# Local attention values turned two blocks of one head at a time, with heads in natural order and weight blocks loaded whole

## The edit

The local scores are laid out head by head with the two blocks of a head beside each other, where before two heads of a block were beside each other. A transpose therefore puts block 0 of a head on partitions 0 to 63 and block 1 on partitions 64 to 127, and `vwin` holds a block's keys in one half of the partitions with all four heads in a row of 256 values. The 16 value matmuls of a local unit now come in two sets of eight, one for each block, each reading a single half of the partitions; the first set stands ahead of the transposes, the second behind them. Heads keep their natural order in `xT`, so weight blocks and the RMS gains no longer have to be reordered on loading: each block is one DMA of 128 KB and not two of 64 KB.

```diff
-        vwin[0] = sb("vwin0", [128, NBLK, 2, 2 * D], stack=att)
+        vwin[0] = sb("vwin0", [128, NL, 2, GC], stack=att)
...
             def load_v(b, u0, u1, done):
                 for i in range(NB * u0, NB * u1):
-                    r0 = QB * i - HALO
+                    r0 = QB * i - HALO - KW * (i % NB)
                     for a, e in v_rows(i):
-                        for s in range(2):
-                            c = D * head0(b) + 2 * D * s
-                            src = v_d[batch0(b):batch0(b) + 2, a:e, c:c + 2 * D]
-                            sp.dma_start(vwin[b % 2][KW * s + a - r0:KW * s + e - r0, i, :, :],
-                                         src.rearrange("x r n -> r x n")).then_inc(done, 16)
+                        src = v_d[batch0(b):batch0(b) + 2, a:e, D * head0(b):D * head0(b) + GC]
+                        sp.dma_start(vwin[b % 2][a - r0:e - r0, i // NB, :, :],
+                                     src.rearrange("x r n -> r x n")).then_inc(done, 16)
...
-                def fetch(dst, src, g, done):
-                    for r in range(2):
-                        rows = slice(64 * r, 64 * r + 64)
-                        if w < NU1:
-                            part = src.rearrange("(m d) (g r f) -> g r d m f", m=2, g=2, r=2)[g, r]
-                            sp.dma_start(dst[rows, :].rearrange("d (m f) -> d m f", m=2), part).then_inc(done, 16)
-                        else:
-                            sp.dma_start(dst[rows, :], src[rows, BLK * g:BLK * g + BLK]).then_inc(done, 16)
-
                 if w >= 1:
                     low_ready(sp, w - 1, 5)
-                fetch(stage, second, 1, w_in[3][s])
+                sp.dma_start(stage[:, :], second[:, BLK:2 * BLK]).then_inc(w_in[3][s], 16)
                 block_free(sp, w, 0)
-                fetch(wraw[:, s, 0, 1, :], first, 0, w_in[0][s])
+                sp.dma_start(wraw[:, s, 0, 1, :], first[:, 0:BLK]).then_inc(w_in[0][s], 16)
...
-                    for j in range(NB):
-                        for m in range(2):
-                            for x in range(2):
-                                c = QB * (NB * (2 * x + m) + j)
-                                t = column(j, m, 0) + KW * x
-                                for rows in halves:
-                                    last = mm(output_bank(g)[rows, c:c + QB],
-                                              vwin[b % 2][rows, NB * i + j, x, D * m:D * m + D],
-                                              probT[rows, n % 2, t:t + QB],
-                                              start=True, stop=True, skip_group_check=True)
...
+                else:
+
+                    pe.wait_ge(pj_done, n + 1)
+                for a in range(NH):
+                    for x in range(2):
+                        t = column(a, 0) + KW * x
+                        c = QB * (NB * (2 * x + a // 2) + j)
+                        last = mm(output_bank(g)[halves[a % 2], c:c + QB],
+                                  vwin[b % 2][halves[j], i, x, D * a:D * a + D],
+                                  probT[halves[j], n % 2, t:t + QB],
+                                  start=True, stop=True, skip_group_check=True)
+                last.then_inc((pj_done, pv_done)[j], 1)
...
             for g in range(G_ALL):
                 qk(g)
+                old = g - LAG_V
+                if old >= 0 and local(old):
+                    local_values(old, 0)
                 if g >= LAG_T:
                     transposes(g - LAG_T)
-                if g >= LAG_V:
-                    values(g - LAG_V)
+                if old >= 0 and local(old):
+                    local_values(old, 1)
+                if old >= 0 and not local(old):
+                    down_values(old)
```

More of the change, by code:

```diff
@@ L165, in fused_kernel @@
         kd = sb("kd", [128, NH, SD], stack=att)
-        vwin[1] = sb("vwin1", [128, NBLK, 2, 2 * D], stack=att)
+        vwin[1] = sb("vwin1", [128, NL, 2, GC], stack=att)
         vd = sb("vd", [HK, 2, 2, GC], stack=att)
@@ L270, in fused_kernel @@
         qk_done, pv_done = sem("qk_done"), sem("pv_done")
+        pj_done = sem("pj_done")
         t_done = sem("t_done")
@@ L420, in v_loads, with column @@
         def v_loads(u0, u1):
[L421 to L428, removed]
+            return sum(len(v_rows(i)) for i in range(NB * u0, NB * u1))
+        def column(a, j):
+            return KW * (NB * a + j)
         def down(g):
@@ L478, in load_w @@
                 s = w % 2
-                def fetch(dst, src, g, done):
-                    for r in range(2):
-                        rows = slice(64 * r, 64 * r + 64)
-                        if w < NU1:
-                            part = src.rearrange("(m d) (g r f) -> g r d m f", m=2, g=2, r=2)[g, r]
-                            sp.dma_start(dst[rows, :].rearrange("d (m f) -> d m f", m=2), part).then_inc(done, 16)
-                        else:
-                            sp.dma_start(dst[rows, :], src[rows, BLK * g:BLK * g + BLK]).then_inc(done, 16)
                 if w >= 1:
                     low_ready(sp, w - 1, 5)
-                fetch(stage, second, 1, w_in[3][s])
+                sp.dma_start(stage[:, :], second[:, BLK:2 * BLK]).then_inc(w_in[3][s], 16)
                 block_free(sp, w, 0)
-                fetch(wraw[:, s, 0, 1, :], first, 0, w_in[0][s])
+                sp.dma_start(wraw[:, s, 0, 1, :], first[:, 0:BLK]).then_inc(w_in[0][s], 16)
                 block_free(sp, w, 2)
-                fetch(wraw[:, s, 2, 1, :], first, 1, w_in[1][s])
+                sp.dma_start(wraw[:, s, 2, 1, :], first[:, BLK:2 * BLK]).then_inc(w_in[1][s], 16)
                 block_free(sp, w, 3)
-                fetch(wraw[:, s, 3, 1, :], second, 0, w_in[2][s])
+                sp.dma_start(wraw[:, s, 3, 1, :], second[:, 0:BLK]).then_inc(w_in[2][s], 16)
             def load_wo(n):
@@ L540, in _ @@
                 if b == 1:
-                    for r in range(2):
-                        for m in range(2):
-                            sp.dma_start(gvec[64 * r:64 * r + 64, m:KT:2],
-                                         rms_d[64 * m:64 * m + 64, r:KT:2],
-                                         allow_slow_non_contiguous=True).then_inc(misc_in, 16)
+                    sp.dma_start(gvec[:, :], rms_d).then_inc(misc_in, 16)
                     load_w(0)
@@ L611, in combine @@
             def combine(w, n):
-                s, count = w % 2, 32 * (w // 2 + 1)
+                s, count = w % 2, 16 * (w // 2 + 1)
                 block = [wraw[:, s, p, 1, :] for p in range(NP)]
@@ L966, in _ @@
                 nc.vector.memset(vwin[x][:, 0, :, :], 0.0).then_inc(zeroed, 1)
-                nc.vector.memset(vwin[x][:, NBLK - 1, :, :], 0.0).then_inc(zeroed, 1)
+                nc.vector.memset(vwin[x][:, NL - 1, :, :], 0.0).then_inc(zeroed, 1)
                 nc.vector.memset(qs[x][:, :, S:], 0.0)
@@ L1024, in sum_four @@
                     ready(dve, qk_done, NU * b)
-                h = slice(n // 2, NH, 2)
+                h = slice(n // 2 * 2, n // 2 * 2 + 2)
                 if n % 2 == 0:
@@ L1108, in normalise_first @@
                 if n == 0:
-                    dve.wait_ge(misc_in, 64)
+                    dve.wait_ge(misc_in, 16)
                 x = xT[:, k, HC * h:HC * h + HC]
@@ L1406, in qk @@
                     for rows in halves:
-                        mm(bank[rows, :].rearrange("p (j a b) -> p j a b", j=NB, a=NH), identb[rows, rows],
-                           mask[rows, which:which + NB, None, :].broadcast_to((64, NB, NH, KW)), start=True,
+                        mm(bank[rows, :].rearrange("p (a j b) -> p a j b", a=NH, j=NB), identb[rows, rows],
+                           mask[rows, None, which:which + NB, :].broadcast_to((64, NH, NB, KW)), start=True,
                            stop=False, skip_group_check=True)
-                    for j in range(NB):
[L1411 to L1414, removed]
-                                for rows in halves:
-                                    last = mm(bank[rows, c:c + KW], q[rows, a, t:t + KW], k[rows, a, t:t + KW],
-                                              start=False, stop=True, skip_group_check=True)
+                    for a in range(NH):
+                        for j in range(NB):
+                            t, c = QB * (NB * i + j), column(a, j)
+                            for rows in halves:
+                                last = mm(bank[rows, c:c + KW], q[rows, a, t:t + KW], k[rows, a, t:t + KW],
+                                          start=False, stop=True, skip_group_check=True)
                 else:
@@ L1422, in qk @@
                             last = mm(bank[halves[h], SD * a:SD * a + SD],
-                                      qd[halves[x], head(p, h), QD * a:QD * a + 64],
-                                      kd[halves[x], head(p, h), :], start=True, stop=True, skip_group_check=True)
```

(29 more changed lines are left out.)

## The program it belongs to

```python
def _attn_ref(q, k, v):              # (4, 8, 576, 64) each
    ...
    out_d = sm_attn(q_d, k_d, v_d)   # q_d, k_d, v_d: means over 4 neighbouring positions
    out_up = np.repeat(out_d, factor, axis=2)
    mask = np.abs(pos[:, None] - pos[None, :]) < factor
    scores = np.where(mask, scale * np.matmul(q, k.transpose(0, 1, 3, 2)), -1000000000.0)
    ...
    return out_up + np.matmul(attn, v)

x = attn_out.transpose(0, 2, 1, 3).reshape(2304, 512)
xn = x / rms * rms_g
x = (silu(xn @ w_gate) * (xn @ w_val)) @ w_out           # w_gate, w_val: 512 x 1536
x = (np.maximum(x @ w_in, 0.0) ** 2) @ moe2_w_out        # w_in: 512 x 2048
```

## Baseline

| | before |
| --- | --- |
| median of three runs | 1030.04 us |
| the profiled execution | 1036.17 us |
| its span | 1034.4 us |
| TensorE matmuls busy | 942.7 us (91%) |
| VectorE / ScalarE / GpSimd busy | 655.1 / 444.1 / 584.4 us |
| products of the layers (L1507), busy / idle before | 511.3 / 50.1 us |
| DMA packets, bytes | 87,563, 64.02 MB |
| weight block loads (`wraw`, `stage`), 64 KB each | 360 + 120 |
| loads of `vwin`, 64 KB each | 64 |

### Profiler output for the unedited kernel

One profiled execution on the slowest core, in us unless ns is written; L12 is line 12 of the kernel. 1 busy time (PEld: TensorE's weight loads), 2 busy tenths in 40 slices (PEclk: granted clock), 3 DMA queues, 4 the chain that ended last, 5 costly groups with the idle time before them and its releaser, 6 DMA issues. The chain is left out here.

```text
span 1034.4 us, 17854 instructions
## 1 busy us (share of the span) xinstructions
PE 942.7 (91%) x6088; PEld 835.3 (81%) x6088; DVE 655.1 (63%) x916; ACT 444.1 (43%) x1067; POOL 584.4 (56%) x611
## 2 busy tenths in 40 slices
PE   6798868999988899988898998999999999999998
PEld 5577657888887888877788887898888998898996
DVE  6578784567777466667444457766786456764553
ACT  3477454544444543435543336542352332532321
POOL 3288356566666666665555567665665454654530
PEclk9887878999999999999999999999999999999999
DMA  8666110222211111111111112222203101031001
GB/s 233 156 191 181 37 36 26 62 62 62 62 42 40 40 40 36 37 36 42 41 42 42 41 38 75 60 74 82 57 26 100 36 28 42 21 101 42 27 16 61
DMA packets 87563, 64.02 MB, mean 62 GB/s; under 512 B 10833, under 2 KB 79281, under 8 KB 87473
## 3 DMA queue, kind: packets, MB, share of 16 engines
q1 hardware_dynamic: 85888, 61.70, 21.3%
q10 hardware_dynamic: 1584, 1.18, 0.4%
HBM read 58.12 MB, written 4.72 MB: 61 GB/s over the span
## 5 line engine op out<-in xcount | busy, mean ns | idle before, releaser
L1507 PE MATMUL bank<-xs,wst 128*128 128x384 f32 x2520 | 511.3, 342 | 50.1 <-ACT gt L824 23.7
L1507 PEld LDWEIGHTS bank<-xs,wst 128*128 128x128 f32 x2520 | 437.3, 189 | 95.5 <-issue 54.9
L637 POOL TENSOR_TENSOR wst<-wraw,wst 128x256 fp32r<-128x256 f32 x240 | 228.6, 972 | 33.7 <-ACT wst L758 30.5
L1562 PE MATMUL bank<-wo,gs 128*128 128x512 f32 x864 | 218.4, 393 | 1.4 <-ACT xT L873 0.8
L758 ACT CAST wst<-wraw 128x256 fp32r<-128x256 f32 x360 | 132.9, 406 | 194.8 <-DMA wraw<-w_dram 130.2
L620 POOL TENSOR_TENSOR wraw<-wraw,stage 128x256 f32<-128x256 f32 x60 | 48.0, 801 | 297.4 <-DMA wraw<-w_dram 297.4
L1537 PE MATMUL bank<-hb,wo 128*128 128x512 f32 x864 | 189.0, 336 | 0.0
L1562 PEld LDWEIGHTS bank<-wo,gs 128*128 128x128 f32 x864 | 160.4, 188 | 29.8 <-DVE gs L1245 1.1
L1537 PEld LDWEIGHTS bank<-hb,wo 128*128 128x128 f32 x864 | 145.6, 188 | 8.3
L1206 DVE TENSOR_TENSOR vt<-u,bank 128x384 f32<-128x384 f32 x120 | 65.9, 549 | 118.0 <-PE bank L1507 117.9
L1145 DVE TENSOR_TENSOR wst<-wraw,wst 128x256 fp32r<-128x256 f32 x120 | 75.6, 630 | 33.7 <-ACT wst L758 33.0
(11 more groups left out here) (109 smaller groups left out, 1007.1 us busy)
## 6 DMA issues: line engine op xcount, KB each, us to landing
wraw<-w_dram SPq DMA_DIRECT2D x360, 64.0 KB, 2.3
stage<-w_dram SPq DMA_DIRECT2D x120, 64.0 KB, 2.3
woraw<-w_dram SPq DMA_DIRECT2D x28, 256.0 KB, 2.9
vquad<-v_dram SPq DMA_DIRECT2D x16, 288.0 KB
out_dram<-xT SPq DMA_DIRECT2D x18, 256.0 KB, 2.5
vwin<-v_dram SPq DMA_DIRECT2D x64, 64.0 KB, 5.0
kp<-k_dram SPq DMA_DIRECT2D x3, 1152.0 KB, 6.0
qs<-q_dram SPq DMA_DIRECT2D x3, 1152.0 KB, 10.8
```

Source lines behind the costliest of these rows:

```text
L637: nc.gpsimd.tensor_tensor(b[:, 1, :], w_source(w, p), b[:, 0, :].bitcast(fp32), ALU.subtract).then_inc(wlp_done, 1)
L1507: last = mm(XY[s % 2][:, 0:HC], wst[:, u % 2, p, pw, 128 * k:128 * k + 128], xs[:, p, px, k, :], start=(p not in CONTINUES and i == 0 and ...
L1562: last = mm(ACC[t][:, :], gs[:, v % 2, m, px, 128 * t:128 * t + 128], wo[:, 2 * j + m, pw, :], start=(j == 0 and n < 18 and i == 0), stop= ...
```

## On the chip

Change in run time: -6.2%.

The kernel after takes 967.92 us (median of four runs, 963.21 to 971.97) against 1029.99 us before; the ratio is 0.9384, interval 0.9326 to 0.9441. That is 62 us less, where 20 us less were forecast.

What follows compares the result with a forecast made beforehand. The prediction took TensorE to bound the kernel, held back in the gated layer by a loop of loads and GpSimd work. Its terms were 1030 - 30 - 4 + 14 = 1010 us, range 990 to 1032.

Steps and rivals of the forecast that it cites:

- The round, as foreseen: Gated layer: the stage, loads and GpSimd loop takes 14.67 us a round, costing TensorE 22.6 and 17.4 us of waits.
- the gain in the gated layer, 30 us: Gated layer: 30 of the 40 us of TensorE's waits for ScalarE and GpSimd would go.
- TensorE's own work per unit: Gated layer: some 13 us a unit, so TensorE becomes the bound when the round could close at about 12.1 us.
- The price of an issue: Gated layer loads: four issues at about 0.64 us take 2.5 us, so the round could close 2.5 us earlier.
- 14 us for the value matmuls: Attention: less overlap makes value matmuls one and a half times as dear, 640 x 22 ns, all on TensorE, which hardly waits.
- 4 us for the start: Start of the kernel: fewer, longer packets and fewer issues of the value loads save an estimated 4 us.
- The forecast's way to slower: Attention: no value matmul overlap, softmax slips (+35 us); loop returns only 15 us: 1050 us; slower by over 1%: chance 0.12.

## Looking back

### Why the prediction was right in direction and too small

**Main cause.** In the gated layer a closed round set the pace. SyncE waited until GpSimd was done with the single tile `stage` and issued eight half-block loads (5.13 us); the last of them landed; GpSimd combined the blocks and formed the rests, and only then was `stage` free again. A round took 13.64 us in the mean. Loads of whole blocks need four issues and 1.76 us, the mean round falls to 11.65 us, and TensorE becomes the bound: it is busy for 395.43 of 400 us, not for 360.04. With whole-block loads alone on the old kernel the time was 970.0 us, against 1032.59 us; with the eight old issues and a second `stage` tile it was 971.76 us. The second number shows that the closed round was the cause, and not the load on the DMA engines.

**The round, as foreseen.** The forecast named this round and its two kinds of wait. That was right: 22.6 us of TensorE's waits for ScalarE's bank copies and 17.4 us of its waits for GpSimd's rests fell to zero. Of these 40 us it counted 30 as gain.

**The step that failed: the gain in the gated layer, 30 us, priced by TensorE's listed waits.** The layer gave 63.5 us. The matmuls of a window show why. Before, 1952 matmuls in 400 us are 204.9 ns each, of which 20.5 ns idle and 184.4 ns busy; after, 2245 are 178.2 ns each, 2.0 ns idle and 176.1 ns busy. Over the layer's 2376 matmuls the idle part gives 44 us and the busy part 20 us. So about a third of the gain stood in the busy column, and all of the listed waits went, not three quarters of them. One reason for the busy part can be estimated: a matmul lasts some 340 ns in the records but follows the one before it after 178 ns, so each of the 80 or so stops lets some 160 ns of it run on that still count as busy. That makes 13 of the 20 us; the rest stays open.

The Trainium skill says in "Perfetto Trace Analysis", section "Identifying the Most-Contended Engine", that matmul busy share is not a good measure of the distance from TensorE's limit, and points to the rate of arithmetic done and to the busy share of weight loads. This case agrees: from 190 to 590 us matmul busy time rose by 10% (360.04 to 395.43 us), that of weight loads by 15% (323.85 to 373.95 us), and the matmuls done by 15% too.

**TensorE's own work per unit** was put at some 13 us, the round of 14.67 us less the listed waits, and below that no shorter round was to help. Both parts were off. The round of 14.67 us was among the three longest of 27, whose mean is 13.64 us; and TensorE's 66 matmuls of a unit took 11.76 us once nothing held them. By the forecast's own two figures the layer would have gained 36 times 1.67 us, 60 us, twice what it entered. That this comes close to the 63.5 us is luck, since each figure was some 1 us too high.

**The price of an issue** was taken as 0.64 us whatever its shape. Four issues of whole blocks took 1.76 us, 0.44 us each, so SyncE was done 3.4 us earlier, not 2.5 us. With blocks split into two DMAs of 128 rows by 512 B, eight issues took 3.65 us (0.46 us each) and the kernel 979.2 us; with two of 64 rows of 1 KB, 4.94 us (0.62 us each) and 1026.74 us. The shape counted more than the number. The Trainium skill, "DMA: Bandwidth & Descriptors", section "Rules for kernel authors", says of two transfers to disjoint partition halves that they serialize and that one transfer over all 128 partitions should be used. The runs agree with the advice (970.0 us against 1032.59 us); the reason it gives, that both halves use the same DMA engines, does not explain an issue time, and no run here shows what does.

**14 us for the value matmuls.** They did become dearer, 45 to 58 ns of busy time each (67 ns were forecast). The mean clock between 20 and 160 us was 0.80 before and 0.73 after (a mixture of the levels 1.2 and 2.4 GHz), but it is not all of it: in the first 20 us, at a clock of 1.00 in both, they cost 36 and 43 ns. The reason forecast for it was that the column half changes only after two matmuls; no run changed the order alone. But the time did not appear: with the change's attention and the old weight loads the kernel took 1028.51 us, 0.9972 of before. The step that failed was that TensorE "hardly waits there" and that work added to it lies on the path in full. Between 20 and 160 us it was busy for 111.66 of 140 us before and for 118.77 us after, with as many matmuls (1612 and 1616) and the first product of the layers at the same time: the 7.1 us more of busy time came out of 28 us in which it stood idle. Some waits moved: the one for the averaged values fell from 7.7 to 4.1 us, one of 3.1 us for GpSimd went, and a new one of 7.8 us for ScalarE's copy of the turned weights came. And doubling the number of value matmuls in the kernel before made it 7 us faster (1025.4 us). How idle time and clock share in that was not settled.

**4 us for the start.** DMA engines were busy for 98% of the first 20 us, not 79%, and moved 269 GB/s, not 191. That belongs to the attention part, with its value loads of 128 KB: the old attention with whole weight blocks stayed at 192 GB/s, and the new one with the old weight loads had 268. Together with the dearer matmuls it came to 3 us faster or nothing, so the 4 us cannot be told apart.

**The forecast's way to slower**, no overlap of value matmuls and little from the round, did not occur: the round gave back 63.5 us, and the attention part made nothing slower.

### What to carry to other kernels

A buffer that is loaded once per round and freed late in it closes a loop through the issuing engine, the load and the consumers. Look for it where the same two starts recur at a constant distance and the first consumer waits for data each time; then add up the serial pieces, and compare with what TensorE needs when it does not wait. A second tile and cheaper issues removed the same 60 us here, and each alone was enough.

To price a stall of TensorE, divide the window by the matmuls in it and compare with a stretch of the same work that does not stall; the idle time gave only 44 of 64 us. And take the mean of many rounds: the one round that the forecast was built on was 1 us longer than the mean.

Where TensorE stands idle for a fifth of the time and runs at a reduced granted clock, as in this attention, do not add its extra work to the time one to one: here twice the value matmuls ended earlier.

### What the runs showed that was not expected

- SyncE's issue of a load took longer for fewer rows. From the first to the last issue of a unit, per load: 64 rows, 64 KB, 0.62 us (1 KB in one piece) and 0.64 us (two pieces of 512 B); 128 rows of 512 B, 64 KB, 0.46 us; 128 rows of 1 KB, 128 KB, 0.44 us.
- 608 further matmuls between 20 and 160 us added 13.3 us of busy time at a granted clock of 0.95, not 0.80, and the kernel was some 7 us faster.
- Packets of 1 KB for 512 B made a difference of some 6 us in 1030 (3 to 9 us), with the number and rows of the loads unchanged.
